# Batch 0's token mixing placed inside batch 1's attention

## The diff under test

Pairs are numbered by batch: pairs 0 to 3 are batch 0's, 4 to 7 batch 1's. The order becomes: batch 0's attention, its angle stage (6 tiles), batch 1's attention, its angle stage, the rest of the mixing. The real part of batch 0's mixing (output tiles 0 to 7) goes into batch 1's attention: tiles 0 and 1, token tile by token tile, between the two halves of pair 4's scores, and one whole tile (2 to 7) behind the transposes of each half of pairs 4, 5 and 6. Tiles 8 and 9 are taken token tile by token tile behind batch 1's angles. PSUM banks and SBUF places are dealt out anew: batch 1's scores have one pair of banks where they had two, and the mixing has banks 0 and 1. Two pieces of the angle weights are split per pair in the first four pairs, the real mixing weights half in the first angle stage and half behind pair 4, and the imaginary ones behind tile 8 and not behind tile 0. The rest of the diff renames and renumbers.

```diff
-        def scores(h, g):
-            return ps[:, 2 * h + g, :]
+        def scores(i, h, g):
+            return ps[:, (4 if h == 0 or i >= B0 else 0) + g, :]
         def turned(g):
-            return ps[0:COLS, 4 + g, 0:GROUP * P]
+            return ps[0:COLS, 2 + g, 0:GROUP * P]
...
+        def mix_bank(g):
+            return ps[:, g % 2 if g < 8 else 4 + g % KD, 0:CH]
...
+            next_k(7)
+            for n in range(2):
+                load_w(w_tokr, n, J_WR + n, n, 576)
+            sp.wait_ge(pv_done, 8)
+            load_v(5)
+            for n in range(2, 6):
                 load_w(w_tokr, n, J_WR + n, n % 2, 576)
+            sp.wait_ge(scores_done, 10)
+            load_q(6)
+            for n in range(6, JOBS_WR):
+                load_w(w_tokr, n, J_WR + n, n % 2, 576)
+            sp.wait_ge(pv_done, 10)
+            load_v(6)
+            sp.wait_ge(scores_done, 12)
+            load_q(7)
+            sp.wait_ge(pv_done, 12)
+            load_v(7)
             sp.dma_start(gln[:, :], g_ln).then_inc(late_in, 16)
             sp.dma_start(bsg[:, :], b_sg).then_inc(late_in, 16)
             for n in range(JOBS_WI):
...
+            angle_stage(0, JOBS_WR // 2)
+            spread_vmean(B0)
+            for i in range(B0, PAIRS):
+                if i < PAIRS - 2:
+                    spread_key_max(i + 2)
+                    tree(i + 2)
+                if i < PAIRS - 1:
+                    spread_vmean(i + 1)
+                for n in range(JOBS_WR // 2 if i == B0 else JOBS_WR, JOBS_WR):
+                    lo("wr", n, J_WR + n, n % 2)
+            angle_stage(1, 0)
             for n in range(JOBS_WI):
                 lo("wi", n, J_WI + n, n % 2)
...
+            for b in range(B):
+                act.preload_act_table(ACT.Exp)
+                attention(b)
+                act.preload_act_table(ACT.Sin)
+                angle_stage(b)
...
+            last_pair(B0 - 1)
+            angle_stage(0, JOBS_WR // 2, {})
+            masked(B0, 0)
+            add_mixed(0)
+            add_mixed(1)
+            masked(B0, 1)
+            for i in range(B0, PAIRS):
+                if i < PAIRS - 2:
+                    key_max(i + 2)
+                if i < PAIRS - 1:
+                    masked(i + 1, 0)
+                if i < PAIRS - 2:
+                    windows(i + 2)
+                if i > B0:
+                    divide(i - 1, 0, 2)
+                    normalise(i - 1, 0)
+                if i < PAIRS - 1:
+                    add_mixed(2 * (i - B0) + 2)
+                    masked(i + 1, 1)
+                if i > B0:
+                    normalise(i - 1, 1)
+                for n in range(JOBS_WR // 2 if i == B0 else JOBS_WR, JOBS_WR):
+                    hi("wr", n, J_WR + n, n % 2, (J_WR + n) // 2)
+                if i < PAIRS - 1:
+                    add_mixed(2 * (i - B0) + 3)
+            last_pair(PAIRS - 1)
+            angle_stage(1, 0, {})
+            dve.wait_ge(resid_done, NT)
+            for g in range(8, 32):
+                add_mixed(g)
+                if g == 8:
                     dve.wait_ge(zi_done, NT)
                     dve.wait_ge(zrl_done, NT)
-                if g < JOBS_WI:
-                    hi("wi", g, J_WI + g, g % 2, (J_WI + g) // 2)
+                if g < 8 + JOBS_WI:
+                    n = g - 8
+                    hi("wi", n, J_WI + n, n % 2, (J_WI + n) // 2)
                 if 18 <= g < 18 + JOBS_CH:
...
+                if i >= B0:
+                    pe.wait_ge(masked_done, i * 2 + h)
+                elif i:
                     pe.wait_ge(masked_done, i * 2 + (h - 1))
+                if i == B0 and h == 0:
+                    pe.wait_ge(resid_done, TPB)
...
+            def mix(g, j0, j1):
+                part, b, h, k = g // 16, g // 8 % 2, g // KD % 2, g % KD
                 wh, wl = ((wrh, wrl), (wih, wil))[part]
                 half, source = ((HALF_R, CH), (CH, S))[part]
-                for k in range(KD):
-                    g = h * KD + (part * 16 + b * 8 + k)
-                    if not (isinstance(g, int) and g < 4):
+                if j0 == 0:
+                    if part == 0:
+                        pe.wait_ge(w_lo, J_WR + JOBS_WR // 2 * (h + 1) if b == 0 else J_WI)
+                    if 2 <= g < 8:
+                        pe.wait_ge(mix_used, g - 1)
+                    elif g >= 12:
                         pe.wait_ge(mix_used, g - 3)
-                    if isinstance(g, int) and g in (2, 3):
-                        pe.wait_ge(zr_done, NT - 3 + g)
-                    z0 = b * TPB * DM + k * P
-                    products(ps[:, 4 + k, 0:CH],
-                             [(zh[:, z0 + j * DM:z0 + j * DM + P], zl[:, z0 + j * DM:z0 + j * DM + P],
-                               wh[:, ds(h * half + j * source, CH)], wl[:, ds(h * half + j * source, CH)])
-                              for j in range(TPB)]).then_inc(mix_done, 1)
-            for part in range(2):
-                for b in range(B):
-                    if part == 0:
-                        pe.wait_ge(w_lo, J_WI)
-                        pe.wait_ge(zrl_done, (b + 1) * TPB)
-                    else:
-                        pe.wait_ge(w_lo, J_CH)
-                        pe.wait_ge(zil_done, (b + 1) * TPB)
-                    if (part, b) == (0, 0):
-                        mix(part, b, 0)
-                        mix(part, b, 1)
-                    else:
-                        with pe.Fori(0, 2) as h:
-                            mix(part, b, h)
+                    elif g >= 10:
+                        pe.wait_ge(zr_done, NT - 11 + g)
+                last = products(mix_bank(g),
+                                [(zh[b][:, j * DM + k * P:j * DM + k * P + P],
+                                  zl[b][:, j * DM + k * P:j * DM + k * P + P],
+                                  wh[:, h * half + j * source:h * half + j * source + CH],
+                                  wl[:, h * half + j * source:h * half + j * source + CH])
+                                 for j in range(j0, j1)], j0 == 0, j1 == TPB)
+                if j1 == TPB:
+                    last.then_inc(mix_done, 1)
+            def mix_by_token(g):
+                for j in range(TPB):
+                    pe.wait_ge(zrl_done, g // 8 * TPB + j + 1)
+                    mix(g, j, j + 1)
+                    mix(g + 1, j, j + 1)
+            pe.wait_ge(warm_set, 1)
+            for n in range(WARM):
+                pe.matmul(ps[:, 7, :], x_nat[:, 0:P], x_nat[:, 0:DM], start=True, stop=True)
+            query_key(0, 0)
+            pe.wait_ge(ident_in, 16)
+            query_key(0, 1)
+            for i in range(B0 - 1):
+                for h in range(2):
+                    query_key(i + 1, h)
+                    turn(i, h)
+                    if h == 1:
+                        weigh(i, 0)
+                    elif i:
+                        weigh(i - 1, 1)
+            weigh(B0 - 2, 1)
+            turn(B0 - 1, 0)
+            turn(B0 - 1, 1)
+            weigh(B0 - 1, 0)
+            weigh(B0 - 1, 1)
+            turn_x(0)
+            turn_x(1)
+            pe.wait_ge(w_lo, JOBS_ATT)
+            for t in range(TPB):
+                angle(t)
+            query_key(B0, 0)
+            mix_by_token(0)
+            query_key(B0, 1)
+            for i in range(B0, PAIRS - 1):
+                for h in range(2):
+                    query_key(i + 1, h)
+                    turn(i, h)
+                    mix(2 * (i - B0) + 2 + h, 0, TPB)
+                    if h == 1:
+                        weigh(i, 0)
+                    elif i > B0:
+                        weigh(i - 1, 1)
+            weigh(PAIRS - 2, 1)
+            turn(PAIRS - 1, 0)
+            turn(PAIRS - 1, 1)
+            weigh(PAIRS - 1, 0)
+            weigh(PAIRS - 1, 1)
+            turn_x(TPB)
+            turn_x(TPB + 1)
+            for t in range(TPB, NT):
+                angle(t)
+            pe.wait_ge(resid_done, NT)
+            mix_by_token(8)
+            for g in range(10, 16):
+                mix(g, 0, TPB)
+            for b in range(B):
+                pe.wait_ge(w_lo, J_CH)
+                pe.wait_ge(zil_done, (b + 1) * TPB)
+                for g in range(16 + 8 * b, 24 + 8 * b):
+                    mix(g, 0, TPB)
...
-        return a.reshape((B, H // 2, 2) + a.shape[2:]).swapaxes(0, 1).reshape((PAIRS, 2) + a.shape[2:])
+        return a.reshape((PAIRS, 2) + a.shape[2:])
```

More of the change, by code:

```diff
@@ L50 @@
 PAIRS = B * H // 2
+B0 = PAIRS // B
 HALF = 3
@@ L126, in build @@
-        pt = [[at(f"pt{h}{g}", 166144 + 3072 * h + 1536 * g, GROUP * P) for g in range(2)]
-              for h in range(2)]
[L128 to L133, removed]
+        turns = [at(f"turns{s}", 192512 + 2048 * s, DM) for s in range(2)]
@@ new lines, in build @@
+        qs = [at(f"qs{s}", 48128 + 6144 * s, S) for s in range(2)]
+        vt = [at(f"vt{s}", 60416 + 6144 * s, S) for s in range(2)]
```

(220 more changed lines are left out.)

288 lines of the change are left out of this document (128 added, 160 removed).

## The program it belongs to

```python
# attention, per head: 31-wide window plus 24 block summaries of keys (max) and values (mean)
a = softmax(concat([where(|i-j| < 16, scale*q@k.T, -1e9), scale*q@k_max.T + log(32)]))
x = a @ concat([v, v_mean])                    # -> x (B, S, 512)
# layer 1
theta = x @ w_theta
zr, zi = x * cos(theta), x * sin(theta)
u = x + einsum('ts,bsd->btd', w_tok_r, zr) + einsum('ts,bsd->btd', w_tok_i, zi)
x = u + relu(u @ w_ch)
# layer 2: gelu(x @ w_in) split in a gate and a value, the value normalised,
# mixed over tokens by w_sg, plus b_sg, times the gate; then x + gated @ w_out
```

## Where the time went without the edit

| what | value |
|---|---|
| time of the profiled execution | 396.28 us |
| span of its trace | 394.5 us |
| TensorE busy | 368.1 us, 93% |
| VectorE, ScalarE, GpSimd busy | 188.7, 136.9, 204.1 us |
| granted TensorE clock, mean of the span | 0.978 |
| bytes moved in the first 70 us | 16.42 MB |
| idle of TensorE's weighing, for the values' DMA | 4.1 us, 2 times |
| idle of TensorE's wide products, for the angles | 3.8 us, 5 times |

### One profiled run, no edit

The page is one execution under the profiler, slowest core; times in us unless marked ns, Lnnn a source line. Parts: engine busy times, 40 slices in busy tenths (PEclk is TensorE's granted clock), DMA queues, the critical chain, the costliest instruction groups (busy, mean ns, idle before and its releaser), DMA issues.

```text
span 394.5 us, 6806 instructions
## 1 busy us (share of the span) xinstructions
PE 368.1 (93%) x2606; PEld 325.4 (82%) x2606; DVE 188.7 (48%) x461; ACT 136.9 (35%) x274; POOL 204.1 (52%) x168
## 2 busy tenths in 40 slices
PE   7497867988899999999999999999999999999996
PEld 3376646876699999999998888888888999998885
DVE  2799867799954411222113752420237646234222
ACT  1399958487980110300011112321236501111000
POOL 2789852498987760542445757752008387332100
PEclk9579989999999999999999999999999999999999
DMA  8979954233102300011001111232000010000222
GB/s 259 343 215 330 259 121 115 82 91 112 40 2 80 108 27 0 0 52 57 0 0 54 55 53 61 59 96 80 0 0 2 0 37 18 0 0 28 106 80 106
DMA packets 13307, 30.85 MB, mean 78 GB/s; under 512 B 1632, under 2 KB 2912, under 8 KB 13280
## 3 DMA queue, kind: packets, MB, share of 16 engines
q1 hardware_dynamic: 13280, 30.48, 25.7%
HBM read 27.33 MB, written 3.15 MB: 77 GB/s over the span
## 4 chain that ended last, share of the span: by engine, by line
PE 79%; DVE 11%; DMA 5%; issue 2%; POOL 1%; SPq 1%; ACT 1%; DVEq 0%; POOLq 0%
PE ps L906 75%; DMA vs<-v_win 3%; DMA vt<-v_t 2%; DVE probs L714 2%; PE ps L962 2%; DVE turns L801 1%; DVE wrh L674 1%; DVE xth L746 1%; DVE xtl L748 1%; DVE zr L814 1%; PE ps L943 1%; PE ps L925 1%; DVE x_nat L736 1%; POOL vtree L450 1%; SPq L343 1%
## 5 line engine op out<-in xcount | busy, mean ns | idle before, releaser
L825 DVE TENSOR_TENSOR resid<-resid,ps 128x384 f32<-128x384 f32 x32 | 17.7, 552 | 60.5 <-PE ps L906 60.5
L559 ACT ACTIVATE probs<-probs,negmax 128x120 f32<-128x120 f32 x96 | 30.2, 390 | 14.4 <-DVE negmax L714 14.4
L539 POOL TENSOR_TENSOR vnl<-vraw,vnh x12 | 16.9, 1444 | 34.2 <-ACT vnh L661 34.2
L906 PE MATMUL ps<-wrh,zl 128*128 128x384 f32 (+1 forms) x96 | 32.1, 334 | 0.0
L906 PE MATMUL ps<-wsh,vnl 128*128 128x384 f32 (+1 forms) x96 | 32.1, 334 | 0.0
L906 PE MATMUL ps<-wrh,zh 128*128 128x384 f32 (+1 forms) x96 | 32.1, 334 | 0.0
L906 PE MATMUL ps<-wsh,vnh 128*128 128x384 f32 (+1 forms) x96 | 32.1, 334 | 0.0
L906 PE MATMUL ps<-wrl,zh 128*128 128x384 f32 (+1 forms) x96 | 32.1, 334 | 0.0
L906 PE MATMUL ps<-wsl,vnh 128*128 128x384 f32 (+1 forms) x96 | 32.1, 334 | 0.0
L906 PE MATMUL ps<-wih,zh 128*128 x96 | 32.1, 334 | 0.0
L906 PE MATMUL ps<-wil,zh 128*128 x96 | 32.1, 334 | 0.0
(11 more groups left out here) (118 smaller groups left out, 1036.8 us busy)
## 6 DMA issues: line engine op xcount, KB each, us to landing
vs<-v_win SPq DMA_DIRECT2D x8, 585.0 KB, 7.6
kt<-k_t SPq DMA_DIRECT2D x8, 400.0 KB, 6.5
qs<-q_t SPq DMA_DIRECT2D x8, 384.0 KB, 6.2
vt<-v_t SPq DMA_DIRECT2D x8, 384.0 KB, 6.6
out<-resid SPq DMA_DIRECT2D x12, 256.0 KB, 2.0
raw<-w_tokr SPq DMA_DIRECT2D x8, 288.0 KB, 2.8
raw<-w_toki SPq DMA_DIRECT2D x6, 384.0 KB, 3.1
raw<-w_sg SPq DMA_DIRECT2D x8, 288.0 KB, 2.9
```

The lines of the kernel that those rows point to most:

```text
L539: pool.tensor_tensor(rows(vnl[b], j, DM), rows(vraw[b], j, DM), rows(vnh[b], j, DM).bitcast(F32), ALU.subtract).then_inc(vnl_done, 1)
L559: last = act.activation(p, p, ACT.Exp, bias=negmax[s][:, j:j + 1], scale=-1.0)
L825: dve.tensor_tensor(resid_tile(k, c), resid_tile(k, c), ps[:, 4 + k, 0:CH], ALU.add).then_inc(mix_used, 1)
L906: last = pe.matmul(dst, a, b, start=n == 0, stop=n == len(every) - 1)
```

## Measured

Change in run time: +8.6%.

The changed kernel takes 429.07 us (median of 4 runs, 428.14 to 431.33), the kernel before 395.83 beside it (392.34 to 397.05). The ratio is 1.0864, 95% interval 1.0777 to 1.0951: 33.2 us slower. The spans of the two profiled executions are 394.5 and 426.4 us, 31.9 apart.

A forecast was written before the change was run, and what follows sets the result against it. TensorE was taken to set the end. Its stages and waits summed to an end of mixing at 225 us, before 211: 14 us more, taken as 11 for overlapping gaps, giving 406 us, range 398 to 413.

The forecast's parts named there:

- the price of the attention: Attention on TensorE: about 4.6 us of work a pair with the mean's transpose; waits there worth about 7 us.
- a discount for overlap: Final adjustment of the total: 14 us more was taken as 11, as some gaps may overlap.
- The sum: TensorE's timeline from the first angle product at 45 us to the mixing's end at 225, before 211: 14 us more.
- The end of batch 0's attention: Nothing behind its last pair and eight weight pieces in half the time: first angle product at 45 us.
- The angle stages and drains: First six tiles end at 66 us; new order fills some 7 of 10.2 us drain; second stage 140.5, drain 151.
- The interleaving: Batch 1's attention, from 80 us: three pairs of 4.6 + 6.24 us and 2 us of stall give 114.
- The gap before the imaginary tiles: Six tiles before the imaginary half run to 170.5 us; its residues are ready only at 174.7.
- The clock: First angle stage: six tiles at 3.2 us, with a slow clock at first, end at 66 us.

## Looking back

### Why the prediction was wrong

It said slower, and that was right; it said 406 us (398 to 413), and the kernel took 429.07. 11 us of loss were forecast and 33.2 measured.

**The main cause of the slowdown.** Split by batch, the kernel has two attentions, two angle stages and two drains (a drain is the time from the last angle product to the last residue of that stage), and what was prepared in the shadow of one long run is needed sooner. TensorE does the same 2606 instructions, but up to the end of the mixing it is idle 37.1 us where it was 16.8, and 55 mixing matmuls behind such waits run at half the clock, for 8.1 us more by their spacing. Together that is 28.4 of the 31.9 us between the two profiled spans. By stage, with every output tile counted at 3.12 us: the attention with the first drain (all up to batch 1's first angle product, less the first angle stage and eight tiles) took 91.4 us where the kernel before took 67.5, 23.9 more; the angle stages 4.7 less; the second drain 6.1 more; the gap ahead of the imaginary tiles 4.8; the slow tiles behind it 1.8. That is the whole of the 31.9. The new waits by releaser: 10.7 us more for exponents, most of it because ScalarE stood before late pieces of the angle weights; 5.7 us for residues in the two drains; 5.0 for the second half of the real mixing weights; 4.8 for batch 0's imaginary residues. Gone are 4.1 us for the values' DMA and 2.8 us for the angles.

**What the runs showed of it.** With the angle weights in places of their own the kernel took 422.93 us, with batch 0's imaginary residues made ahead of the second angle stage 421.16, with both 417.26. So some 11 of the 33.2 us came back. Not all of that is the two edits' by the traces: with the places only 1.95 us were gained ahead of the first angle product, and with the early residues 4.3 us were gained before any moved work ran. Splitting all real weights in the first angle stage gave 428.44: the 5.0 us wait went, and the waits of the first drain grew from 3.0 to 7.3 us, so that edit only moved the wait. The remaining 22.7 us (417.26 against 394.59 beside it) are not separated by a run, and what they would come to in another arrangement of the loads stays open; the profile of that kernel still shows 24.6 us idle, 7.8 more than before, and 45 slow mixing matmuls.

**The step that failed.** It is the price of the attention, and with it a discount for overlap that did not come. The sum allows the attention, with the first drain and without its tiles, 75.0 us (45 to the first angle product, and from 66 to 121 less eight tiles of 3.12); it took 91.4. That is 16.4 of the 17.6 us by which the sum's end of the mixing, 225 us, fell short of the 242.6 in the trace. Taking 11 for the sum's 14 put the forecast another 3 us too low.

**The sum, term by term.**
- The end of batch 0's attention. The first angle product was put at 45 us; it came at 51.45. The prediction noted that the eight weight pieces come in half the time, but from the 42 us that it read for the first four pairs (in the kernel before these were two of each batch, not batch 0's four) it allowed 3 us for everything else. ScalarE works in order: a piece whose load was late by 5.76 us held up the exponents of the next pair, and TensorE waited 6.75 and 3.70 us. Term mis-sized by 6.4 us.
- The angle stages and drains. Six tiles took 19.2 us each time, against 21 and 19.5 in the sum, and the two drains 10.0 and 9.8 against 10.2 and 10.5. These were right. But the first drain with the scores behind it, up to the interleaving, took 15.8 us for the 14 forecast.
- The interleaving. From pair 5's first scores to the end of the three pairs, 34 us were forecast with 2 us of stall, and 41.2 measured: 4.99 us of wait for the real weights' residues, and then one tile of 5.95 us where 3.33 is usual, at half the clock. Term mis-sized by 7 us.
- The gap before the imaginary tiles: 4.2 us forecast, 4.8 measured. Right, and removed by making the residues earlier.
- The clock. The sum had a slow clock only at the start of the angle stage. It showed in both drains, behind the wait for the real weights and behind the gap, too: 8.1 us in all by the matmuls' spacing.
- The last step, from a sum of 14 us to 11 "as some gaps may overlap". Nothing overlapped: these waits lie one behind another on TensorE, in different stages.

The direction was right for the reason given, that the change makes new waits while it adds no products. The size was not.

**What the interleaving was worth.** The prediction held that the interleaving could fill little. With the three edits above the kernel took 418.18 us; with the same tiles in one block ahead of batch 1's attention it took 426.96. The interleaving is worth 8.8 us in this order, part of it through a higher clock (0.98 for 0.76 in that stretch). It does not win against the kernel before because that kernel's own order already ran the second four pairs in 25.5 us, and by batch they take 36.0 us without tiles and, with them, 44.4 us less some 20 us of tiles, 24.4. The gain was real and was spent on the cost of the new order.

### What to carry to other kernels

When an order of stages is split, list everything that was prepared in the shadow of the old one (weights, residues, loads), write beside each the time by which it is now needed, and price the engine that stands in front of it in program order: an in-order engine that waits for a late load delays all that is behind it. Interleaving pays for the waits of its own order; compare it with the waits of the order that it replaces. Add to each wait of TensorE the slow matmuls that may follow it, and do not take a discount for overlap where the waits lie in series on one engine.

### What the hardware showed that I had not expected

In the first drain TensorE waited 1.84 and 1.16 us, and the 12 mixing matmuls and the scores behind the second wait took 4.21 and 1.45 us at 1.2 GHz; the mean granted clock was 0.78 from 70.7 to 86.5 us. The same 12 matmuls behind the same two waits (1.85 and 1.16 us) took 2.58 us in the run with the angle weights in places of their own, where the granted clock stayed at 1.00, and ran slowly again (granted clock 0.50) in the run that had both these places and the early residues. So the same wait had a different price from one run to another. The Trainium skill, "TensorE: Matmul & The Clock Gate", section "What's actually happening", says that the array's clock passes half or all of its pulses depending on its recent activity, and that the number of slow matmuls of one kernel varies from run to run. The trace agrees on the two levels: 0.32 and 0.17 us from one matmul's start to the next. On the second, 4.21 and 2.58 us are of two kernels with the same instructions in that place, not of one kernel run twice.

VectorE's cast of 128x576 took 0.45 us with GpSimd idle beside it (at 64.33 us, in the run with all real weights split in the first angle stage), and 1.16 us when it started at 67.94 there, while GpSimd made a `zl` from 67.50 to 68.78: it ended 0.32 us behind GpSimd's end. The Trainium skill, "SBUF — State Buffer", section "Who interferes with whom", says that such a cast can take the port pair shared with GpSimd, and that whichever engine comes second waits for the whole instruction of the first. These rows agree. Four casts there took 1.14 to 1.30 us beside GpSimd, three of them in the chain of the first drain: that is part of why the weights were dear to split there.
